# A fused attention and expert kernel on one core: the negative log gates of chunks 6 to 11 written by ScalarE's log, without VectorE's maximum behind it

**Trace summary.** The page is one execution under the profiler, slowest core; times in us unless marked ns, Lnnn a source line. Parts: engine busy times, 40 slices in busy tenths (PEclk is TensorE's granted clock), DMA queues, the critical chain, the costliest instruction groups (busy, mean ns, idle before and its releaser), DMA issues.

```text
span 480.9 us, 8937 instructions
## 1 busy us (share of the span) xinstructions
PE 428.2 (89%) x3440; PEld 399.6 (83%) x3440; DVE 334.7 (70%) x656; ACT 242.6 (50%) x484; POOL 136.0 (28%) x112
## 2 busy tenths in 40 slices
PE   2577799999999999999999999905999999999994
PEld 1354588999889999899999999804999999999993
DVE  1586779887886766876666888652877867967831
ACT  3182567766654546554466666520643644553420
POOL 0520212324314423124333375140022033023112
PEclk9797999999999999999999999965999999999998
DMA  8999663830023030200070010019286676667200
GB/s 287 409 359 393 232 191 113 279 94 2 11 84 110 35 94 1 65 30 33 23 261 0 3 49 1 0 55 329 92 278 210 220 250 213 248 202 258 81 31 31
DMA packets 31477, 68.00 MB, mean 141 GB/s; under 512 B 2612, under 2 KB 22092, under 8 KB 31040
## 3 DMA queue, kind: packets, MB, share of 16 engines
q1 hardware_dynamic: 24640, 53.09, 32.7%
q10 hardware_dynamic: 4480, 9.49, 5.2%
q0 software_dynamic: 2304, 4.74, 2.7%
HBM read 55.47 MB, written 14.19 MB: 145 GB/s over the span
## 4 chain that ended last, share of the span: by engine, by line
PE 76%; DMA 10%; DVE 5%; issue 4%; ACT 1%; POOL 1%; POOLq 0%; SPq 0%; ACTq 0%; DVEq 0%
PE acc L1272 21%; PE bank L1255 20%; DMA xs<-dispatched 8%; PE bank L1317 7%; PE acc L1317 7%; PE bankA L1232 3%; PE bank L1304 3%; PE bankA L1304 3%; PE bankA L1170 2%; PE bankA L1152 2%; PE bankA L1255 2%; PE acc L1284 1%; PE bankA L1154 1%; DMA nl<-in_f_logit 1%; PE bank L1206 1%
## 5 line engine op out<-in xcount | busy, mean ns | idle before, releaser
L481 POOL TENSOR_SCALAR mu<-mu 128x384 f32<-128x384 f32 x64 | 79.9, 1248 | 179.8 <-ACT mu L603 179.7
L871 DVE TENSOR_TENSOR g_raw<-mh,ml 128x384 f32<-128x384 f32 x64 | 35.9, 562 | 48.7 <-ACT ml L611 48.3
L1272 PE MATMUL acc<-w_out_hi,g_hi 128*128 128x392 f32 x192 | 65.7, 342 | 0.7 <-DVE g_lo L884 0.5
L961 DVE TENSOR_TENSOR w_lo<-stage,w_hi 128x768 fp32r<-128x768 f32 x64 | 59.7, 953 | 9.1 <-ACT w_hi L620 9.1
L1272 PE MATMUL acc<-w_out_hi,g_lo 128*128 128x392 f32 x192 | 65.2, 340 | 0.0
L1272 PE MATMUL acc<-w_out_lo,g_hi 128*128 128x392 f32 x192 | 65.2, 340 | 0.0
L1255 PE MATMUL bank<-xT_hi,w_in_hi 128*128 128x384 f32 x177 | 64.5, 365 | 0.6 <-issue 0.4
L500 POOL DMA_INDIRECT out<-xa,tok x24 | 28.5, 1189 | 126.0 <-DVE xa L992 108.1
L1255 PE MATMUL bank<-xT_lo,w_in_hi 128*128 128x384 f32 x177 | 59.5, 336 | 0.0
L1255 PE MATMUL bank<-xT_hi,w_in_lo 128*128 128x384 f32 x177 | 59.4, 336 | 0.0
L613 ACT ACTIVATE g_hi<-g_raw 128x384 fp32r<-128x384 f32 x64 | 33.6, 525 | 44.0 <-DVE g_raw L871 44.0
(11 more groups left out here) (164 smaller groups left out, 1034.9 us busy)
## 6 DMA issues: line engine op xcount, KB each, us to landing
stage<-in_moe_w SPq DMA_DIRECT2D x16, 1536.0 KB, 7.6
qkk<-in_qk SPq DMA_DIRECT2D x12, 704.0 KB, 4.6
dispatched<-far SPq DMA_DIRECT2D x4, 1158.0 KB, 10.7
xs<-dispatched SPq DMA_DIRECT2D x8, 579.0 KB, 7.3
vt<-in_v SPq DMA_DIRECT2D x12, 384.0 KB, 4.3
w_in_raw<-in_moe_w_in ACTq DMA_DIRECT2D x4, 768.0 KB, 9.6
w_turned<-in_moe_w_out_turned ACTq DMA_DIRECT2D x1, 3072.0 KB, 18.0
w_out_raw<-in_moe_w_out ACTq DMA_DIRECT2D x2, 1536.0 KB, 16.6
```

The source lines that it names most:

```text
L481: nc.gpsimd.tensor_scalar(mu[:, n % 2], mu[:, n % 2], E20, None, ALU.min).then_inc(s_um, 1)
L871: vec.tensor_tensor(g_raw[:, (n - 1) % GR], mh[:, (n - 1) % 2], ml[:, (n - 1) % 2], ALU.mult).then_inc(s_g, 1)
L961: vec.tensor_tensor(lo[:, part], stage[m][:, part], hi[:, part].bitcast(FP32), ALU.subtract).then_inc(s_lo, 1)
L1272: last = mm(acc_bank[j][:, 0:WO], gT[a][:, n % GR, j * P:(j + 1) * P], w[b][:, f], start=(f == 0 and a == b), stop=(f == NF1 - 1 and a == 1))
```

**Timings so far.**

- median of 3 runs: 482.64 us (481.05 to 482.66)
- the profiled execution's own time: 482.74 us
- its span in the profile: 480.9 us
- mean granted TensorE clock: 0.961 of full speed
- TensorE matmul busy: 428.2 us (89%)
- VectorE busy: 334.7 us (70%)
- ScalarE busy: 242.6 us (50%)
- GpSimd busy: 136.0 us (28%)

**Computes.**

```python
f = 1.0 / (1.0 + np.exp(-f_logit))            # f_logit: [2, 8, 768, 48], normal, mean 2.0, spread 0.5
for t in range(S):
    state = f[:, :, t, :, None] * state + np.einsum('bhd,bhe->bhde', k[:, :, t], v[:, :, t])
    y[:, :, t] = np.einsum('bhd,bhde->bhe', q[:, :, t], state)
# x = y laid out as 1536 tokens x 384
h = x @ w_in; g = h * np.tanh(np.log1p(np.exp(h))); x = g @ w_out
# then: each token goes to its best of 8 experts, at most 384 tokens each
h = np.maximum(disp @ w1, 0.0); y = h @ w2    # per expert, scaled by the gate's probability
```

**Patch.** For groups 3 and 4 (`k >= PLAIN`) ScalarE's log is written to `nl` itself and VectorE's maximum is left out, in the prologue, the opening and the body of the way that the first flag chooses by default. `SAFE` goes from 40.0 to 39.0. A logit at or below the bound gives a log near 40, so that the column sum sets the second flag; behind it the logits are loaded again and the maximum is taken then. TensorE waits for a semaphore of these two groups, `s_pl`, beside the old one.

```diff
-SAFE = 40.0
+SAFE = 39.0
+PLAIN = 3
...
 # ScalarE
-            def gate(k):
+            def gate(k, unsafe):
...
-                nc.scalar.activation(x, x, ACT.Ln, bias=1.0).then_inc(s_fn, 1)
+                if k < PLAIN or unsafe:
+                    nc.scalar.activation(x, x, ACT.Ln, bias=1.0).then_inc(s_fn, 1)
+                else:
+                    nc.scalar.activation(nl[:, a:b, 0:DM], x.rearrange("p (t n) -> p t n", t=b - a), ACT.Ln, bias=1.0
+                                         ).then_inc(s_pl, 1)
+
+            def logits_again():
+                for k in range(PLAIN, len(GATES)):
+                    a, b = GATES[k]
+                    act.dma_start(fb[:, k % 2, 0:(b - a) * DM].rearrange("p (t n) -> p t n", t=b - a), f_in[:, a:b]
+                                  ).then_inc(s_again, 16)
...
                 with act.Else():
+                    logits_again()
                     run(BODY + TAIL, True, TG)
 # VectorE
-            def gate(k):
+            def gate(k, unsafe):
+                if k >= PLAIN and not unsafe:
+                    return
...
                 vec.scalar_tensor_tensor(nl[:, a:b, 0:DM], nl[:, a:b, 0:DM], -1.0, x, ALU.mult, ALU.max
-                                         ).then_inc(s_nl, 1)
+                                         ).then_inc(s_nl if k < PLAIN else s_pl, 1)
+
+            def exact_logs():
+                dve.wait_ge(s_again, 16 * (len(GATES) - PLAIN))
+                for k in range(PLAIN, len(GATES)):
+                    a, b = GATES[k]
+                    x = fb[:, k % 2, 0:(b - a) * DM].rearrange("p (t n) -> p t n", t=b - a)
+                    vec.scalar_tensor_tensor(nl[:, a:b, 0:DM], x, -1.0, nl[:, a:b, 0:DM], ALU.mult, ALU.max
+                                             ).then_inc(s_exact, 1)
...
                 with dve.Else():
+                    exact_logs()
                     run(BODY + TAIL, True, TG)
 # TensorE
+            def gates_ready(k):
+                pe.wait_ge(s_nl, min(k + 1, PLAIN))
+                if k >= PLAIN:
+                    pe.wait_ge(s_pl, k + 1 - PLAIN)
+
             def total(i, unsafe):
-                pe.wait_ge(s_nl, (FIRST, len(GATES))[i])
+                gates_ready((FIRST, len(GATES))[i] - 1)
...
             def pre(T, unsafe):
-                pe.wait_ge(s_nl, gate_of(T) + 1)
+                gates_ready(gate_of(T))
...
                 with pe.Else():
+                    pe.wait_ge(s_exact, len(GATES) - PLAIN)
                     run(BODY + TAIL, True, TG)
```

More of the change, by code:

```diff
@@ L330, in build @@
         s_fbp = sem("later_logit_bounded")
+        s_again, s_exact = sem("logits_in_again"), sem("logs_exact")
+        s_pl = sem("later_neg_log_gate")
         s_fb, s_fe, s_fn, s_nl = sem("logit_bounded"), sem("gate_exp"), sem("gate_log"), sem("neg_log_gate")
@@ L659, in run @@
                     elif item[0] == "gate":
-                        gate(item[1])
+                        gate(item[1], unsafe)
                     elif item[0] == "pre":
```

**Forecast.** The prediction took the opening to be bound by VectorE's full queue, for which TensorE waits; 482.6 us less 1.3 us for the maximum of chunks 6 to 8, all else at nothing, gave 481.3 us, range 479.0 to 482.8.

**After the run.** Run time stayed within half a per cent, down by 0.46%.

| | before | after |
|---|---|---|
| median of 21 runs each | 482.64 us | 480.62 us (478.81 to 481.75) |
| the profiled execution's own time | 482.74 us | 480.05 us |
| its span | 480.9 us | 478.2 us |
| VectorE busy | 334.7 us | 332.1 us |
| mean granted TensorE clock | 0.961 | 0.963 |

The ratio is 0.9954, with a 95% interval of 0.9943 to 0.9966: 2.2 us less, by the interval 1.6 to 2.8 us.

A forecast was written before the change was run, and what follows sets the result against it.

The forecast's parts named there:

- a small gain, within 0.5%: Whole kernel: 481.3 us likeliest against 482.6; chance 0.82 of staying within 0.5%, 0.13 faster, 0.05 slower.
- the prediction's 1.3 us: Opening, VectorE's queue before chunk 2's y matmuls: the maximum of chunks 6 to 8 stands in the chain with 1.27 us.
- the maximum of chunks 9 to 11 is worth nothing: Opening: this 1.35 us maximum lies behind chunk 2's y matmuls, and the column sums needing it start only after them.
- the rest of the run carries the gain to the end: After the opening: TensorE is busy nearly all the time, so what is won in the opening should be kept.
- its fall moves with the work: TensorE's clock in the opening: if its fall moves with the work, the gain stays 1.3 us.
- it doesn't fall: TensorE's clock in the opening: if the shorter wait prevents the fall, y matmuls and sums gain some 2 us more.
- its rise stays where it is: TensorE's clock in the opening: part of the column sums stays slow, and the gain is about 0.7 us.
- The slower side: Flag and body's first matmuls: half-speed stretch lasts through them, some 3 us extra, about 485 us; slower by over 0.5%: 0.05.

**Why the prediction was right, and what it left out.**

**That the change is a small gain, within 0.5%: right.** Forecast were 481.3 us in a range of 479.0 to 482.8 us; measured were 480.62 us, 0.46% less than before. That it stayed within 0.5% was close, and the interval of the ratio, 0.9943 to 0.9966, reaches over that bound. The main cause is one instruction: VectorE's maximum of chunks 6 to 8 stood in its queue in front of the mask of chunk 2's scores, for which TensorE waited (the prediction's 1.3 us). Without it chunk 2's y matmuls start 1.27 us earlier (9.96 instead of 11.23 us behind the maximum of chunks 3 to 5). With the whole change in place and a spare maximum of the same size put at that spot, the gain was gone: 11.24 us again, and a ratio to the kernel before of 1.0011 (0.9989 to 1.0033).

**That the maximum of chunks 9 to 11 is worth nothing: borne out by the trace.** It was said to be hidden behind the y matmuls. With only chunks 6 to 8 written directly the opening was as short as with both (15.17 against 15.30 us from the same mark). With only chunks 9 to 11 written directly the y matmuls started 11.28 us behind the mark, as in the kernel before. The times alone (ratios 0.9965, 0.9946 to 0.9984, and 0.9978, 0.9956 to 1.0000) can't rule out a few tenths of a microsecond for it.

**That the rest of the run carries the gain to the end: right.** The kernel after was 1.96 us ahead at the maximum of the column sums, at 43 us, and 2.01 us ahead at 327 us, where the experts' matmuls begin.

**The gain of 1.3 us: the term that was too small is the clock, which the sum set at nothing.** The measured gain is 2.2 us (1.6 to 2.8 us). The prediction named three ways for the clock: its fall moves with the work, and the gain stays 1.3 us; it doesn't fall, and some 2 us more are gained; its rise stays where it is, and the gain is 0.7 us. None came: the fall stayed where it was, and the rise came 3.5 us earlier.

In both traces it fell at 36.8 to 36.9 us, while TensorE waited for VectorE. In the kernel after TensorE was at work again 0.5 us later and the clock was back at 40.2 us; in the kernel before it was 1.8 us later, and the clock came back at 43.7 us. So the column sums ran at full clock, and from the end of the y matmuls to the maximum of the sums it took 2.15 instead of 2.77 us: 0.6 us more gain. The sums themselves ended 1.1 us sooner, but their maximum then waited 0.48 us for VectorE, which still had a weight to split.

Three other traces show the same pairing. With the spare maximum TensorE was at work again 1.6 us behind the fall, the clock was at half for 6.8 us, and it took 2.90 us. With only chunks 6 to 8 written directly the y matmuls began 0.35 us before the fall, and with only chunks 9 to 11 written directly 0.6 us behind it; both times the clock was at half for 3.4 us, and it took 2.22 and 2.16 us. The last of these still has the maximum of chunks 6 to 8 in front of the mask, and its clock fell 1.2 us later by the mark than in the kernel before. So where the fall lies against the work counts, and that is not the change's alone. The page "TensorE: Matmul & The Clock Gate" of the Trainium skill, section "What's actually happening", says of the clock gate that "the default state is throttled, and activity releases the throttle"; these traces agree in that each rise came behind renewed work (2.8 to 5.2 us behind its start).

That a full clock alone gives this part, without the removed maxima, is shown by the kernel before with 13 matmuls of no use in TensorE's two gaps: both maxima in place, the y matmuls starting as late as ever, the clock at 1.00 in all of that stretch, 2.16 us to the maximum of the sums and 1.79 instead of 3.22 us for the y matmuls, ratio 0.9961 (0.9944 to 0.9977). Its opening was 2.0 us shorter, as the prediction priced a clock that doesn't fall. The same page, section "HAM oscillation — how this bites in real kernels", advises for a matmul with few rows, which waits on DMA between its tiles, to restructure the loop so that TensorE stays warm. No run here restructures a loop; the filled one agrees in so far as keeping the clock at full was worth 0.4%, even by work that computes nothing.

**The slower side**, in which the half-speed stretch would last into the body, did not come: the stretch became shorter.

**The time against the trace.** 1.27 and 0.6 us make 1.9 us; the medians say 2.2 us (1.6 to 2.8 us), which agrees. The two spans differ by 2.7 us because the clock also rose sooner in the experts' first matmuls of the one traced execution (6.01 against 6.70 us for the same 36); in traces of the other kernels that part varied from 5.84 to 7.23 us. Over the timed executions the median time at half clock was 35.4 us after and 38.5 us before. The 3.1 us between them fit the opening (3.4 instead of 6.8 us). Whether the change does anything to the experts stays open.

**What to carry to other kernels.**

In an in-order queue the cost of an instruction is what stands behind it: of two equal maxima one was worth its whole 1.27 us and the other, 5 us later, nothing that the traces show, and the chain of waits told them apart beforehand. Where the granted clock is at half level near the place, ask not only when TensorE starts after the change but how soon after the fall of the clock it is at work again: with 0.5 instead of 1.8 us the gain in the trace was 1.9 instead of 1.3 us here. Before counting on such a gain, look at more executions than one, as the fall of the clock, counted from the same instruction, moved by up to 1.2 us between the traces. A gap of TensorE that can't be closed can be filled with matmuls into a free bank. They have to end before the real work is released, so take their length from a row of the same shape, weight load and all, and measure the whole kernel: of three fillings tried here one gained.

**What was not expected of the hardware.**

A gap of 1.96 us in TensorE's work shortly before the y matmuls was followed by 3.4 us at half clock in the kernel after and 6.8 us in the kernel before, with 1.3 us of difference in the start of the next work. No gap near the fall was longer than 2.0 us (1.59 and 1.96 us in the kernel before), and in one trace the clock fell 0.35 us behind the start of the y matmuls, with TensorE at work. Filling 3.4 us of such gaps with 13 matmuls made the kernel before faster by 0.39%, nearly the gain of the change itself; 23 matmuls, 5.5 us, made it slower by 0.87%. In its trace 3.1 us of the loss came 300 us later, where TensorE waited 5.0 instead of 1.8 us for the experts' slots, for a reason that these runs don't show. A 128x128 matmul of 4-byte numbers with its own weight load took 0.24 us at full clock, where one with 64 columns of weights took 0.13 us (8 of them in 1.02 us).
